# Attention on one core: a three-deep ring of decay buffers, ScalarE takes relu and rounding, and GpSimd's sums move to other steps

**Profile.** One profiled execution on the slowest core, in us unless ns is written; L12 is line 12 of the kernel. 1 busy time (PEld: TensorE's weight loads), 2 busy tenths in 40 slices (PEclk: granted clock), 3 DMA queues, 4 the chain that ended last, 5 costly groups with the idle time before them and its releaser, 6 DMA issues.

```text
span 877.7 us, 15041 instructions
## 1 busy us (share of the span) xinstructions
PE 744.6 (85%) x5483; PEld 554.5 (63%) x5483; DVE 466.8 (53%) x1248; ACT 320.2 (36%) x589; POOL 216.0 (25%) x280
## 2 busy tenths in 40 slices
PE   0086988899984279999999999999869999999997
PEld 0075978888883245555565655566536788877885
DVE  6979999999945746555464646463303500000000
ACT  7889898987611011111112121112111222222221
POOL 0345564745251010201111111112612210000000
PEclk9999899888986569997999999999969999999999
DMA  8294966868451313222140505063332899988991
GB/s 284 61 275 99 274 154 219 189 214 215 118 138 28 116 57 111 89 75 97 33 166 28 171 28 171 28 243 127 124 104 80 307 362 372 322 310 301 326 325 59
DMA packets 93100, 149.24 MB, mean 170 GB/s; under 512 B 21781, under 2 KB 70577, under 8 KB 92272
## 3 DMA queue, kind: packets, MB, share of 16 engines
q1 hardware_dynamic: 65584, 116.12, 39.8%
q0 software_dynamic: 11328, 23.80, 9.4%
q10 hardware_dynamic: 16128, 8.52, 3.5%
HBM read 112.58 MB, written 19.93 MB: 151 GB/s over the span
## 4 chain that ended last, share of the span: by engine, by line
PE 64%; DVE 12%; issue 6%; DMA 5%; SPq 5%; ACT 5%; another core or an unknown queue 1%; POOL 1%; ACTq 0%; DVEq 0%; POOLq 0%
PE bank L975 15%; PE bank L988 14%; PE bank L1093 9%; PE bank L1102 9%; PE bank L927 6%; SPq L282 5%; DMA arena<-in_a_im 3%; PE bank L860 2%; PE bank L1012 2%; DMA arena<-sorted 2%; PE bank L964 1%; DVE arena L1178 1%; DMA arena<-arena 1%; PE bank L1001 1%; DVE arena L1193 1%
## 5 line engine op out<-in xcount | busy, mean ns | idle before, releaser
L975 PE MATMUL bank<-arena 128*128 128x384 f32 x384 | 145.7, 514 | 0.0
L988 PE MATMUL bank<-arena 128*128 128x384 f32 x384 | 142.1, 505 | 0.0
L860 PE MATMUL bank<-arena 96*128 96x224 f32 (+1 forms) x384 | 89.5, 397 | 16.6 <-ACT arena L611 9.6
L1093 PEld LDWEIGHTS bank<-arena 128*128 128x128 f32 x816 | 94.1, 192 | 5.4 <-ACT arena L767 0.9
L1093 PE MATMUL bank<-arena 128*128 128x128 f32 x816 | 94.7, 275 | 0.7 <-ACT arena L767 0.7
L1102 PE MATMUL bank<-arena 128*128 128x384 f32 x272 | 93.4, 486 | 0.0
L860 PEld LDWEIGHTS bank<-arena 96*128 96x128 f32 x384 | 79.9, 228 | 21.0 <-issue 14.7
L409 POOL DMA_DIRECT2D arena<-arena x129 | 72.0, 569 | 81.9 <-DVE arena L1218 76.5
L988 PEld LDWEIGHTS bank<-arena 128*128 128x128 f32 x384 | 69.1, 193 | 34.7
L975 PEld LDWEIGHTS bank<-arena 128*128 128x128 f32 x384 | 68.6, 194 | 35.1 <-issue 3.0
L1671 DVE SCALAR_TENSOR_TENSOR arena<-bank,arena 128x384 f32<-128x384 f32 x17 | 10.5, 616 | 148.9 <-PE bank L1102 148.9
(11 more groups left out here) (266 smaller groups left out, 1160.9 us busy)
## 6 DMA issues: line engine op xcount, KB each, us to landing
arena<-in_moe_w SPq DMA_DIRECT2D x50, 1536.0 KB, 7.7
arena<-arena POOLq DMA_DIRECT2D x47, 144.0 KB, 3.6
arena<-arena SPq DMA_DIRECT2D x46, 144.0 KB, 3.7
arena<-in_v SPq DMA_DIRECT2D x6, 1024.0 KB, 10.0
arena<-in_a_re SPq DMA_DIRECT2D x12, 384.0 KB, 4.3
arena<-in_a_im SPq DMA_DIRECT2D x12, 384.0 KB, 4.9
arena<-in_q SPq DMA_DIRECT2D x12, 384.0 KB, 6.6
arena<-in_k SPq DMA_DIRECT2D x12, 384.0 KB, 7.4
```

Of the source, the lines that this page charges most:

```text
L860: mm = pe.matmul(bank[i][:, to:to + width], keys[p][0:SD, j * KW + e * P:j * KW + (e + 1) * P], queries[p][0:SD, from_:from_ + width], sta ...
L975: mm = pe.matmul(pP[f % 2][:, 0:CAP], w1_sb[p][:, kt * FF + f * P:kt * FF + (f + 1) * P], xeT[p][:, kt * CAP:(kt + 1) * CAP], start=(kt == ...
L988: mm = pe.matmul((pY, pKV)[m % 2][:, 0:DM], hT[p][:, f * CAP + t * P:f * CAP + (t + 1) * P], w2_sb[p][:, f * DM:(f + 1) * DM], start=(f == ...
L1093: mm = pe.matmul(slot_hidden[f % 4][:, 0:P], w1_sb[p][:, kt * FF + f * P:kt * FF + (f + 1) * P], xeT[p][:, kt * P:(kt + 1) * P], start=(kt ...
```

**Old kernel.**

- time, median of 3 runs: 858.9 us (855.28 to 862.5)
- the profiled execution: span 877.7 us, 15041 instructions
- PE, DVE, ACT, POOL busy: 744.6, 466.8, 320.2, 216.0 us
- DVE busy in 100 to 120 and 120 to 140 us: 19.76 and 19.72 us
- ACT busy in the same: 19.38 and 15.64 us
- PE busy in the same: 18.22 and 16.07 us
- first scan of a chunk (line 1178) starts: 96.14 us, and of the next 135.48 us

**Reference program.**

```python
def _attn_ref(q, k, v, a_re, a_im):
    B, H, S, D = q.shape                      # 4, 8, 768, 48
    mag = np.sqrt(a_re * a_re + a_im * a_im)
    scale = np.minimum(mag, 0.999) / (mag + 1e-06)
    a_re_n, a_im_n = (a_re * scale, a_im * scale)
    ...
    for t in range(S):
        ar, ai = (a_re_n[:, :, t, :, None], a_im_n[:, :, t, :, None])
        new_re = ar * S_re - ai * S_im
        new_im = ar * S_im + ai * S_re
        kv = np.einsum('bhd,bhe->bhde', k[:, :, t], v[:, :, t])
        S_re, S_im = (new_re + kv, new_im)
        y[:, :, t] = np.einsum('bhd,bhde->bhe', q[:, :, t], S_re)
    return y
...
    x = attn_out.transpose(0, 2, 1, 3).reshape(B * S, H * D)
    x = _moe_ref(x=x, **moe_kwargs)
    return _moe2_ref(x=x, **moe2_kwargs)
```

**Patch.** The decays get three buffers of each kind, taken in turn by unit (half of a chunk), and other waits ahead of their loads. The turns are rounded by ScalarE's conversion to int32 rather than by VectorE's magic number, and the scaling to turns is folded into it and into VectorE's next operation. The halving and the cap of the logarithm become a Relu on ScalarE. The squares of the imaginary parts are written to `en` (to `keys[1]` for chunk 1), so `t1` goes away, and the exponential that writes `en` waits for GpSimd's sum. GpSimd's four sums of a chunk get new waits and another place in its list. Tables of ScalarE are named ahead of three stages. The diff, cut where it only renames or sets constants:

```diff
...
         RUN = P + 2
-        are, aim, qn, kn, t1, mg, ep, en, sn = (at(W) for _ in range(9))
+        are, aim, spare, qn, kn, mg, ep, en, sn = (at(W) for _ in range(9))
         t2, t3, cs = (at(TILES * RUN) for _ in range(3))
...
         gate = at(HALF // P * RUN, BF16)
+        turns = sn.bitcast(I32)
...
         def half(t, g):
...
+        def re_of(n, g):
+            return (half(are, 0), half(are, 1), half(spare, 0))[(2 * n + g) % 3]
+
+        def im_of(n, g):
+            return (half(aim, 0), half(aim, 1), half(spare, 1))[(2 * n + g) % 3]
+
+        def tiles_of(piece):
+            return piece.rearrange("p (j t) -> p j t", t=P)
+
         def by_tile(t, g):
...
         def in_run(t, g):
             return by_run(t, g)[:, :, 2:RUN]
+
+        def im_squared(n):
+            return keys[1] if n == 1 else en
         def pair(b, i):
...
         def _(sp):
             def load_decays(n, g):
                 cols = slice(g * HALF, (g + 1) * HALF)
-                if n >= 1:
-                    sp.wait_ge(ev("ratio_parts"), 2 * (2 * (n - 1) + g + 1))
-                sp.dma_start(half(are, g), a_re[n, :, cols]).then_inc(ev(f"decays_in{g}"), 16)
-                sp.dma_start(half(aim, g), a_im[n, :, cols]).then_inc(ev(f"decays_in{g}"), 16)
+                arrived = ev(f"decays_in{n % 2}{g}")
+                if 2 * n + g >= 3:
+                    sp.wait_ge(ev("ratio_parts"), 2 * (2 * n + g - 2))
+                sp.dma_start(re_of(n, g), a_re[n, :, cols]).then_inc(arrived, 16)
+                sp.dma_start(im_of(n, g), a_im[n, :, cols]).then_inc(arrived, 16)
             def load_qk(n, g):
...
                         sp.dma_start(dst, src).then_inc(ev(f"packed{g}"), 16)
+                    if g == 0 and a == 2 and n + 2 < NC:
+                        load_decays(n + 2, 0)
                     if g == 1 and a == 2 and n + 2 < NC:
-                        for one in range(2):
-                            load_decays(n + 2, one)
+                        load_decays(n + 2, 1)
...
                     pack(n, g)
+                    if n == 0 and g == 0:
+                        load_decays(2, 0)
                 if n + 1 < NC:
...
             link(pool.memset(by_run(gate)[:, :, 0:2], 0.0))
+            link(pool.memset(cap_log[:, :], LN_CAP))
+            link(pool.memset(cap_inverse[:, :], 1.0 / 0.999))
             pool.memset(half_pi[:, :], math.pi / 2).then_inc(ev("constants"), 1)
...
             def magnitude(n, g):
                 pool.wait_ge(ev("squared"), 2 * (2 * (n - 1) + g + 1))
-                pool.wait_ge(ev("carried"), 2 * (n - 1) + g + 1)
-                pool.tensor_tensor(half(mg, g), half(mg, g), half(t1, g), ALU.add).then_inc(ev("mag2"), 1)
+                if g == 0:
+                    pool.wait_ge(ev("levels"), 2 * (n - 1) + 2)
+                else:
+                    pool.wait_ge(ev("products"), 4 * (2 * (n - 1)) + 4)
+                pool.tensor_tensor(half(mg, g), half(mg, g), half(im_squared(n), g), ALU.add).then_inc(ev("mag2"), 1)
             def log_steps(n, g):
-                pool.wait_ge(ev("tangent"), 2 * n + 2)
-                pool.wait_ge(ev("halved"), 2 * n + g + 1)
+                pool.wait_ge(ev("tangent" if g == 0 else "scanned"), 2 * n + 2)
+                pool.wait_ge(ev("shortfall"), 2 * n + g + 1)
                 pool.wait_ge(ev("corrections"), 2 * n + g + 1)
-                pool.tensor_tensor(in_run(t2, g), in_run(t2, g), by_tile(t1, g), ALU.subtract).then_inc(ev("log_steps"), 1)
+                pool.tensor_tensor(in_run(t2, g), in_run(t2, g), by_tile(mg, g), ALU.add).then_inc(ev("log_steps"), 1)
             def pack_sines(n, g, a):
...
                 if 1 <= n < NC - 1:
-                    for g in range(2):
-                        magnitude(n + 1, g)
+                    magnitude(n + 1, 0)
                 for g in range(2):
...
                         pack_sines(n, g, a)
+                        if 1 <= n < NC - 1 and g == 0 and a == 1:
+                            magnitude(n + 1, 1)
                 if n + 1 < NC:
...
             def squares(n):
...
                 for g in range(2):
-                    act.wait_ge(ev(f"decays_in{g}"), 32 * (n + 1))
-                    act.wait_ge(ev("halved"), 2 * (n - 1) + g + 1)
+                    act.wait_ge(ev(f"decays_in{n % 2}{g}"), 32 * (n // 2 + 1))
                     act.wait_ge(ev("log_steps"), 2 * (n - 1) + g + 1)
-                    act.activation(half(mg, g), half(are, g), ACT.Square).then_inc(ev("squared"), 1)
-                    act.activation(half(t1, g), half(aim, g), ACT.Square).then_inc(ev("squared"), 1)
+                    if n >= 2:
+                        act.wait_ge(ev(f"packed{g}"), PACKS * (n - 1))
+                    act.activation(half(mg, g), re_of(n, g), ACT.Square).then_inc(ev("squared"), 1)
+                    act.activation(half(im_squared(n), g), im_of(n, g), ACT.Square).then_inc(ev("squared"), 1)
                     yield
...
             def log_res(n):
-                for g in range(2):
-                    act.wait_ge(ev(f"decays_in{g}"), 32 * (n + 1))
+                act.preload_act_table_set("natural_log")
+                for g in range(2):
+                    act.wait_ge(ev(f"decays_in{n % 2}{g}"), 32 * (n // 2 + 1))
                     if n >= 1:
                         act.wait_ge(ev("carried"), 2 * (n - 1) + g + 1)
-                    act.activation(in_run(t3, g), by_tile(are, g), ACT.Ln).then_inc(ev("log_re"), 1)
+                    act.activation(in_run(t3, g), tiles_of(re_of(n, g)), ACT.Ln).then_inc(ev("log_re"), 1)
                     yield
...
             def log_mags(n):
...
                     act.activation(half(mg, g), half(mg, g), ACT.Ln).then_inc(ev("log_mag"), 1)
+                    act.wait_ge(ev("log_mag"), 2 * n + g + 1)
+                    if n == 0:
+                        act.wait_ge(ev("runs_cleared"), 2)
+                    act.activation(in_run(t2, g), by_tile(mg, g), ACT.Relu, scale=-0.5, bias=cap_log[:, 0:1])\
+                       .then_inc(ev("shortfall"), 1)
                     yield
...
             def inverses(n):
+                act.preload_act_table_set("natural_log_exp_and_others")
                 for g in range(2):
...
                     act.wait_ge(ev("log_mag"), 2 * n + g + 1)
-                    act.activation(half(t1, g), half(mg, g), ACT.Exp, scale=-0.5).then_inc(ev("inverted"), 1)
+                    act.activation(half(mg, g), half(mg, g), ACT.Exp, scale=-0.5).then_inc(ev("inverted"), 1)
                     yield
...
             def corrections(n):
...
                     act.wait_ge(ev("inverted"), 2 * n + g + 1)
-                    act.activation(half(t1, g), half(t1, g), ACT.Ln, scale=1e-6, bias=1.0).then_inc(ev("corrections"), 1)
+                    act.activation(half(mg, g), half(mg, g), ACT.Ln, scale=1e-6 / 0.999, bias=cap_inverse[:, 0:1]).then_inc(ev("corrections"), 1)
                     if g == 1:
...
                     act.activation(in_run(cs, g), in_run(cs, g), ACT.Arctan, scale=-1.0).then_inc(ev("angles"), 1)
-                    act.wait_ge(ev("angles"), 2 * n + g + 1)
-                    act.activation(in_run(cs, g), in_run(cs, g), ACT.Copy, scale=1.0 / TWO_PI).then_inc(ev("in_turns"), 1)
+                    yield
+
+            def rounds(n):
+
+                for g in range(2):
+                    act.wait_ge(ev("scanned"), 2 * n + g + 1)
+                    act.activation(by_tile(turns, g), in_run(t3, g), ACT.Copy, scale=1.0 / TWO_PI).then_inc(ev("rounded"), 1)
+                    yield
+
+            def rounds_and_squares(n):
+
+                for _ in zip(rounds(n), squares(n + 1)):
                     yield
...
             def waves(n):
...
             def decays(n):
+                act.preload_act_table_set("natural_log_exp_and_others")
                 for g in range(2):
...
                     yield
+                    if 1 <= n < NC - 1:
+                        act.wait_ge(ev("mag2"), 2 * (n + 1) + g + 1)
                     act.activation(by_tile(en, g), in_run(t2, g), ACT.Exp, scale=-1.0).then_inc(ev("decayed"), 1)
...
             def chunk_waves(n):
...
                 yield from angles(n)
-                yield from squares(n + 1) if n + 1 < NC else (None, None)
+                yield from rounds_and_squares(n) if n + 1 < NC else rounds(n)
                 yield from waves(n)
...
             for s in range(STEPS):
-                first, second, third, fourth = ((2, 0, 0, 0), (2, 3, 5, 0), (0, 2, 2, 2), (0, 2, 4, 0))[s % B]
+                first, second, third, fourth = ((2, 0, 0, 0), (2, 3, 5, 0), (0, 2, 2, 0), (0, 1, 3, 4))[s % B]
                 if s < STEPS - B:
...
                     u = 2 * n + g
-                    dve.wait_ge(ev("in_turns"), u + 1)
+                    dve.wait_ge(ev("angles"), u + 1)
                     if n >= 1:
...
                     yield
```

(58 more changed lines are left out.)

**After the run.** The edit cost 3.2% of the run time.

| | time, median | against the kernel before |
|---|---|---|
| kernel before, beside these runs | 858.1 us (6 runs, 855.28 to 862.5) | |
| changed kernel | 885.0 us (6 runs, 881.38 to 888.55) | 1.0321, 95% interval 1.0290 to 1.0352 |

The change costs 26.9 us. The profiled execution of the changed kernel took 881.38 us, with a span of 879.6 us. The profiled execution of the kernel before was a slow one behind the attention, 609.0 us from TensorE's last turn of rows to the end of the span where the other five kernels took 583.1 to 588.6 us, so its span of 877.7 us can't be set against the 879.6 us.

The account below looks back on a forecast made before the run. ScalarE and VectorE, both nearly full preparing the next chunk, were taken as the bound at 39.3 us a chunk. ScalarE's +4.2 us over four chunks gives 17, less about 2 for VectorE: +15, so 873 us, range 853 to 885.

Parts of the forecast that it names:

- The stall of 7.0 us: In chunks 1 to 4, ScalarE's second growing decay waits for GpSimd's second sum, until 119.8 us instead of 112.85, 7 us later.
- two Relus: On ScalarE in each chunk, two added Relus cost about 1.5 us, as 0.84 us instructions follow each other every 0.75 us.
- a table load: On ScalarE in each chunk, the last logarithm finds its table already loaded, saving 1.28 us.
- the wait for the decays: The three-deep ring removes ScalarE's wait for the decays: 8.4 us over four chunks, or 2.1 a chunk.
- the wait for a tangent: On ScalarE in each chunk, a wait on the tangent goes away, saving about 0.9 us.
- The gain of VectorE in the last chunk: Two roundings and two halvings leave VectorE; this relief counts only in the last chunk, about -2 us.
- The forecast way to the other side: ScalarE catches up within the step, VectorE's 2.3 us show over five chunks: 848 us; faster by over 1% had chance 0.20.

**Why the forecast had the right sign and was too small.**

The forecast was 873 us with a range up to 885 us, from a sum of +15 us. The change cost 26.9 us. Its ratio of 1.0321, taken on the 858.9 us that the forecast started from, is 886.5 us, just above the range.

**The main cause, forecast and shown: one of GpSimd's sums came too late, and ScalarE stood for it. It is some 22 of the 27 us.** The change writes the squares of the imaginary parts into the buffer of the growing decays, so that decay must wait for GpSimd's sum of the squares. It also puts the second sum behind six transfers and makes it wait for four products of VectorE. In one chunk of the changed kernel those products end at 129.7 us and the transfers at 130.5 us, so the wait alone would have cost nearly as much as both. ScalarE then stood 6.6 us in each of four chunks, 26.5 us in all. With that sum alone put back behind the first one, its wait for the products left out and the rest of the change kept, the kernel took 860.9 us beside 855.9 us before, and a chunk fell from 44.2 to 38.7 us. With the late sum and ScalarE's wait alone in the kernel before, it took 873.7 us, and a chunk 44.1 instead of 39.4 us.

**The stall of 7.0 us was well sized; two costs beside it were too low or missing.** The forecast took +7.0 for the stall, +1.5 for two Relus, -1.3 for a table load, -2.1 for the wait for the decays and -0.9 for the wait for a tangent, so +4.2 us a chunk and 17 us for four. Measured: a stall of 6.6 us and +4.8 us a chunk (39.4 to 44.2), 19.1 us for four. The sum left out that the rounding, now on ScalarE, must wait for VectorE's scan: the scaling to turns followed the arctangent at once, while the rounding stands 1.1 to 1.4 us in each of the four chunks. Two Relus cost about 2 us and not 1.5: a logarithm and its Relu start 0.89 us apart, and the next work 0.84 us later (137.58, 138.47 and 139.31 us), where, in the kernel before, the next work came 0.73 us behind each logarithm. These costs are more than the missing 0.6 us a chunk, and how much of them shows isn't settled, since the loop with the stall alone and no rounding was as slow (44.1 us), and the loop with rounding and no stall was faster than before (38.7 us).

**The step that failed: the kernel's start was priced at nothing.** The sum counted only the chunks of the loop, and the start cost 8.2 us, counted at the second shrinking decay of chunk 1 (80.9 instead of 72.7 us). TensorE's first matmul came 7.8 us later. There is no work of TensorE to hide behind in the first chunk, so the preparation itself is the path. Relus ahead of the first reciprocals moved the table load from 10.62 to 13.25 us, though 0.7 us of this is a later load of the decays. The rounding stood 2.3 us for its scan. By the third product, 3.0 us were lost. The logarithms and Relus of chunk 1 then stood ahead of five transfers in ScalarE's list, which cost 2.6 us more. These transfers began at 43.5 us, not 37.9 us, took 2.2 us longer from there to the first matmul, and their data landed last before TensorE's first matmul, at 56.0 us instead of 48.2 us. With these transfers issued ahead of the logarithms and Relus of chunk 1, the first matmul came at 52.6 us and the ratio fell from 1.0321 to 1.0255 (878.5 us beside 855.9 us), by intervals that just touch. This share was readable beforehand: the chain of waits of the kernel before runs through ScalarE's logarithm, its table load and VectorE's first products.

**The gain of VectorE in the last chunk isn't seen at the end.** The forecast took off 2 us for roundings and halvings that VectorE no longer does. From the decays of chunk 5 to the end of the attention the kernel took 38.8 us, before 38.4 us. The last roundings stand ahead of those decays, in the stretch from the decays of chunk 4 to those of chunk 5. There the loss was 3.7 us, where the three chunks before it lost 4.5, 4.2 and 6.6 us, so part of the gain may lie in it; no run separates it. VectorE now waited itself, 17.1 us in six waits for ScalarE's reciprocals and 10.2 us in five for its decays, against 2.4 and 0.9 us before. That fits a relief, of four instructions of 0.57 us a chunk, that turned for the most part into idle time.

Together: +2.1 in the four chunks, +8.2 at the start and +2.4 at the end (the gain of 2 us that isn't seen there, and 0.4), over the forecast of +15, give 27.7 us, and the traces show 27.8 us at the end of the attention.

**The forecast way to the other side.** It was that the sum would come early enough, and that VectorE's 2.3 us a chunk would then show over five chunks, 848 us. With the sum made early it was 5 us slower than before, not 11 faster: the loop gained 2.6 us over four chunks (157.6 to 155.0), and the start lost 6.7 us. Of the 2.3 us a chunk taken off VectorE, 0.7 showed. Putting the start's transfers first beside the early sum bought nothing more in time (862.7 us), though the first matmul came 2.1 us earlier; TensorE met a wait of 5.2 us for packed data, and the longest had been 2.9 us.

What stays open is how the 3.0 us up to the third product divide between Relu, rounding and the later load, and why the transfers took 2.2 us longer. Only their place was moved alone.

**ScalarE's written order and its tables.** That ScalarE does the stages in written order is read off the timeline of the changed kernel: nothing ran between the shrinking decay at 124.86 us and the growing one at 132.33 us, and the copies, the table load and the logarithms behind it followed without a gap. The Trainium skill, Perfetto Trace Analysis, section "Tensor Engine Instruction (MATMUL, LD_WEIGHTS)", says that ACT, DVE and GPSIMD are strict FIFO; the trace agrees. The second logarithm after an exponential ran without a load between them in the changed kernel, at 102.35 us, where the kernel before had one of 1.28 us at 124.93 us. The Trainium skill, ScalarE: Activation LUTs, section "Table sets: the hidden batching unit", names a set that holds both functions; the trace agrees.

**What to carry to other kernels.**

When a change lets one buffer serve two purposes, the new wait is as long as its slowest producer's queue, so price what that producer itself waits for, and its place in its own engine's list, behind issues of transfers too. An engine that works in written order passes a stall on to everything that stands behind, and idle time elsewhere in its list absorbs only part of it: of 7.1 us a chunk, 4.7 showed where the stall was put into the kernel before (39.4 to 44.1 us), and of 6.6 us a chunk, 5.5 where it was taken out of the changed one (44.2 to 38.7 us). Price the start of a pipelined kernel by itself, since instructions that are free in the loop are on the path there, and look first at what stands ahead of the transfers that the first consumer waits for.

**What the runs showed that was not expected.**

GpSimd's sum of 128x768 took 1.7 to 1.8 us in the changed kernel, where it never ran beside a scan of VectorE, and 5.33 us in three chunks of the kernel before, where two scans of 3.44 us together ran in that time. VectorE's two scans took 3.44 us with that sum beside them and 3.44 to 3.46 us without. It was otherwise in chunk 1 of the kernel before, where the scans started first, at 66.09 us, and the sum at 66.33 us: there the sum took 3.14 us and the two scans 5.02 us. A single scan that began when a sum was already running took 2.08 us, against 1.77 us for one that ran alone (both at line 1178, at 96.14 and 135.48 us). The new places of the sums saved GpSimd these 3.5 us in three chunks and 1.3 us in chunk 1, and over the whole kernel it was 12.5 us less busy (216.0 to 203.5 us). No gain in time is seen from it: after the long sum it had stood idle for 3.68 us before its next transfers.
